# First expert pass on rows of the first eight tiles, five routing groups, and another order of attention's loads

## The diff under test

The routing groups become five, (0, 4, 8, 12, 15, 18), and the first two hold tiles 0 to 7. The front tiles of unit 0 hold rows of those eight tiles alone: after group 1 the running count of expert 0 is raised to 256 where it is lower, so that its later rows get ranks of 256 or more, and slots between stay unfilled. The register read and the conditional wait before the front loads go. Both passes of unit 0 now cover all eight chunks; the eighth was a full five-tile product before. The last group's choice, counts and places move between the first pass's products, and the 21 keep-clock products go. Weight chunks 6 and 7 are loaded and split after attention. In attention the loads of q and k go out one tile ahead of those of k and v, and `k_dec` has two buffers.

```diff
+KEPT = FRONT[0] * BLK
-GROUPS = (0, 4, 9, 14, 18)
+GROUPS = (0, 4, 8, 12, 15, 18)
+EARLY = GROUPS[2]
-SCATTER_AT = {10: (0,), 11: (1,), 12: (2,), 13: (3,), 15: (4, 5), 16: (6,), 17: (7, 8)}
-SPLIT_AT = {4: 0, 5: 1, 8: 2, 9: 3, 10: 4, 13: 5, 15: 6, 18: 7}
+SCATTER_AT = {10: (0,), 11: (1,), 12: (2,), 13: (3,), 14: (4,), 15: (5,), 16: (6,), 17: (7,)}
+ZERO_AT = {t: t - 3 for t in range(3, 3 + E)}
+SPLIT_AT = {4: 0, 5: 1, 8: 2, 9: 3, 12: 4, 16: 5}
...
@@ sync, attention @@
-                if t >= 3:
-                    sp.wait_ge(out_done, t - 2)
-                    sp.wait_ge(u_done, updates(t - 2))
-                sp.dma_start(qk_sb[t % 3][:, :, :, :], qk[t]).then_inc(qk_in[t % 3], 16)
...
+            def load_qk(t):
+                if t >= 3:
+                    sp.wait_ge(scores_done, 2 * (t - 2))
+                    sp.wait_ge(q_dec_done, updates(t - 3) + (1 if (t - 3) % CB == CB - 1 else 0))
+                sp.dma_start(qk_sb[t % 3][:, :, :, :], qk[t]).then_inc(qk_in[t % 3], 16)
+            def load_kv(t):
+                if t >= 3:
+                    sp.wait_ge(out_done, t - 2)
+                    sp.wait_ge(u_done, updates(t - 2))
+                sp.dma_start(kv_sb[t % 3][:, :, :], kv[t]).then_inc(kv_in[t % 3], 16)
...
+            for t in range(3, NT):
+                load_kv(t)
+                if t + 1 < NT:
+                    load_qk(t + 1)
...
                 if t + 1 in SPLIT_AT:
                     load_chunk(SPLIT_AT[t + 1], SPLIT_AT[t + 1])
...
-                if t in (6, 7, 8, 9):
-                    zero_tail(2 * t - 12)
-                    zero_tail(2 * t - 11)
+                if t in ZERO_AT:
+                    zero_tail(ZERO_AT[t])
+            load_chunk(FE - 2, FE - 2)
@@ sync, first unit @@
-            sp.wait_ge(need_done, 1)
-            enough = nc.sync.value_load(meta[0:1, META_NEED:META_NEED + 1], min_val=1, max_val=2)
-            sp.wait_ge(rows_early, 16 * 2 * GROUPS[2])
-            sp.sem_inc(passed_sp, 1)
-            sp.wait_ge(rows_filled, enough)
-            sp.sem_inc(passed_sp, 1)
+            sp.wait_ge(rows_early, 16 * 2 * EARLY)
             for j in range(FRONT[0]):
                 load_rows(j, 0)
-            sp.wait_ge(rows_filled, 2)
+            load_chunk(FE - 1, FE - 1)
+            sp.wait_ge(rows_filled, 1)
@@ scalar @@
             for s in range(NT + 2):
                 step(s)
-            softplus(NG - 1)
...
-            relu_first(0, 0)
-            act.wait_ge(g_ready, 1)
-            nc.scalar.activation(gate2[:, 0:NT], g_a[:, :], ACT.Exp).then_inc(g_done_exp, 1)
-            for f in range(1, FE - 1):
+            for f in range(FE):
                 relu_first(f, 0)
+                if f == 2:
+                    split_high(FE - 2, w_hi, (FE - 2) * CHUNK)
+                if f == 3:
+                    split_high(FE - 1, w_hi, (FE - 1) * CHUNK)
+                if f == 4:
+                    act.wait_ge(g_ready, 1)
+                    nc.scalar.activation(gate2[:, 0:NT], g_a[:, :], ACT.Exp).then_inc(g_done_exp, 1)
...
@@ vector @@
                 if k == 1:
...
+                    first = before_sum[0:1, hi * E:hi * E + 1]
+                    link(ts(hole[0:1, :], bank[0:1, TOTALS:TOTALS + 1], -1.0, float(KEPT), ALU.mult, ALU.add))
+                    link(stt(first, hole[0:1, :], 0.0, first, ALU.max, ALU.add))
...
-            first_choice(NG - 1)
-            second_choice(NG - 1)
-            sum_picks(NG - 1)
-            place_rows(NG - 1)
...
+            first_choice(NG - 1)
             for j in range(FRONT[0]):
                 x_low(0, j)
             h_low_first(0, 0)
...
+            second_choice(NG - 1)
+            sum_picks(NG - 1)
+            h_low_first(1, 0)
+            place_rows(NG - 1)
+            tt(g_a[:, :], top[:, 1, :], top[:, 0, :], ALU.subtract).then_inc(g_ready, 1)
+            for f in range(2, FE):
                 h_low_first(f, 0)
...
@@ tensor @@
             pe.wait_ge(split_done, 1)
-            keep_clock(21)
-            count(NG - 1)
...
             for j in range(FRONT[0]):
                 transpose_x(0, j)
             keep_clock(8)
             first1(0, 0)
-            for f in range(1, FE - 1):
+            first1(1, 0)
+            first2(0, 0)
+            first1(2, 0)
+            count(NG - 1)
+            first2(1, 0)
+            for f in range(3, FE):
                 first1(f, 0)
                 first2(f - 1, 0)
...
```

More of the change, by code:

```diff
@@ L40 @@
 FRONT = (2, 3)
-NU_MAX = (2 * TOK - E) // UN + E
+KEPT = FRONT[0] * BLK
+NU_MAX = (2 * TOK + KEPT - E) // UN + E
 NU = NU_MAX + NU_MAX % 2
-NV = E * ((TOK - 1) // UN + 1)
+NV = E * ((TOK + KEPT - 1) // UN + 1)
 NBT = NU * TPU
@@ L68 @@
 PER_TURN = 1.0 / (2.0 * np.pi)
-GROUPS = (0, 4, 9, 14, 18)
+GROUPS = (0, 4, 8, 12, 15, 18)
 NG = len(GROUPS) - 1
[L73 to L78, removed]
-SCATTER_AT = {10: (0,), 11: (1,), 12: (2,), 13: (3,), 15: (4, 5), 16: (6,), 17: (7, 8)}
-SPLIT_AT = {4: 0, 5: 1, 8: 2, 9: 3, 10: 4, 13: 5, 15: 6, 18: 7}
+EARLY = GROUPS[2]
+GMAX = 4
+SOFT_AT = {6: 0, 10: 1, 14: 2, 17: 3}
+FIRST_AT = {6: 0, 10: 1, 14: 2, 17: 3}
+SECOND_AT = {7: 0, 11: 1, 15: 2, 18: 3}
+COUNT_AT = {8: 0, 12: 1, 16: 2, 18: 3}
+PLACE_AT = {9: 0, 13: 1, 17: 2, 19: 3}
+SCATTER_AT = {10: (0,), 11: (1,), 12: (2,), 13: (3,), 14: (4,), 15: (5,), 16: (6,), 17: (7,)}
+ZERO_AT = {t: t - 3 for t in range(3, 3 + E)}
+SPLIT_AT = {4: 0, 5: 1, 8: 2, 9: 3, 12: 4, 16: 5}
 LAST_ORDER = (0, 8, 9, 10, 11, 12, 13, 14, 1, 2, 3, 4, 5, 6, 7, 15)
@@ L83 @@
 TOTALS = RANKS + GMAX * E
-META_V, META_LAST, META_NEED = NU, 2 * NU, 2 * NU + 1
+META_V, META_LAST = NU, 2 * NU
 TABLES = {}
@@ L158, in build @@
         sin_ready = keep("sin_ready", [P, 1])
-        meta = keep("meta", [1, 2 * NU + 2], I32)
+        meta = keep("meta", [1, 2 * NU + 1], I32)
         def tab(name, rows=P):
@@ L172, in build @@
             q_dec = [keep(f"q_dec{i}", [P, PAIRS, C], F32, st) for i in range(2)]
-            k_dec = keep("k_dec", [C, DM], F32, st)
+            k_dec = [keep(f"k_dec{i}", [C, DM], F32, st) for i in range(2)]
             state = keep("state", [P, PAIRS, D], F32, st)
@@ L177, in build @@
             wg = keep("wg", [P, KD_TILES, 2 * E], F32, st)
-            used = ATTN_W + 3 * 2 * DM + 3 * 2 * DM + 2 * DM + DM + DM // 2 + 3 * 2 * DM + 2 * DM + KD_TILES * 2 * E
+            used = -(-ATTN_W // 8) * 8 + 3 * 2 * DM + 3 * 2 * DM + 2 * DM + 2 * DM + DM // 2 + 3 * 2 * DM + 2 * DM + KD_TILES * 2 * E
             keep("below_rows", [P, 2 * RING * CHUNK + TPU * DM - used], F32, st)
             half_rows = 2 * KD_TILES * UN // DM
[L181 to L184, removed]
+            x_sb = [keep(f"x_sb{i}", [C, DM], F32, st) for i in range(EARLY)]
+            keep("below_late_rows", [P, (half_rows - EARLY) * DM], F32, st)
+            x_sb += [keep(f"x_sb{i}", [C, DM], F32, st) for i in range(EARLY, NT)]
+            keep("below_routing", [P, (half_rows - (NT - EARLY)) * DM + 4 * UN], F32, st)
             def grid(name, n=GMAX * E, dt=F32):
@@ L206, in build @@
             odd = grid("odd", 1)
-            need = grid("need", 1)
+            hole = grid("hole", 1)
         wide = ctx.enter_context(ExitStack())
@@ L246, in build @@
         picked_done, counted, ranked, pos_done = sem("picked_done"), sem("counted"), sem("ranked"), sem("pos_done")
-        need_done, meta_done, g_ready, g_done_exp = sem("need_done"), sem("meta_done"), sem("g_ready"), sem("g_done_exp")
+        meta_done, g_ready, g_done_exp = sem("meta_done"), sem("g_ready"), sem("g_done_exp")
         y_pos_done = sem("y_pos_done")
@@ L293, in logit_bank @@
         def logit_bank(k):
-            return ps[6 + k % 2]
+            return ps[7 - k % 2]
         def walk_mlp(eng, step, tail=0):
@@ L320, in steps_before @@
         def steps_before(g):
-            return FE * g + FE - 1
+            return FE * g + FE
         def w_at(f):
@@ L340, in y_wait @@
         def y_wait(eng, g, j):
-            if j < TPU - 1:
-                eng.wait_ge(y_ready, (TPU - 1) * g + j + 1)
+            if isinstance(g, int) and g == 0 and j < FRONT[0]:
+                eng.wait_ge(p2_done, 2 * FE - 1)
+            elif j < TPU - 1:
+                eng.wait_ge(y_ready, (TPU - 1) * g + j)
             else:
@@ L350, in y_wait_last @@
             if j < front - 1:
-                eng.wait_ge(y_ready, (TPU - 1) * last + j + 1)
+                eng.wait_ge(y_ready, (TPU - 1) * last + j)
             elif j == front - 1:
@@ L354, in y_wait_last @@
             elif j < TPU - 1:
-                eng.wait_ge(y_ready, (TPU - 1) * last + j)
+                eng.wait_ge(y_ready, (TPU - 1) * last + j - 1)
             else:
@@ L378, in zero_tail @@
                              zeros_sb[:, :].unsqueeze(1).to_broadcast((BLK, KD_TILES, P))).then_inc(x_zero, 16)
-            for t in range(NT):
+            def load_qk(t):
[4 more added lines that the diff above has]
+            def load_kv(t):
                 if t >= 3:
@@ L383, in _ @@
```

(110 more changed lines are left out.)

5 lines of the change are left out of this document (removed).

## What the kernel has to compute

```python
def _attn_ref(q, k, v):                      # (4, 8, 576, 64)
    scores = scale * np.matmul(q, k.transpose(0, 1, 3, 2))
    Dmat = np.where(rel >= 0, gamma[:, None, None] ** rel[None, :, :], 0.0)
    return np.matmul(scores * Dmat[None, :, :, :], v)

def _moe_ref(x, w_gate, w_noise, noise, w1, w2):   # N, D, E, F = 2304, 512, 8, 1024
    logits = x @ w_gate
    noise_scale = np.log1p(np.exp(x @ w_noise))
    noisy_logits = logits + noise_scale * noise
    top2 = np.argpartition(-noisy_logits, 2, axis=1)[:, :2]
    ...                                            # top2_w: softmax over the two
    for e in range(E):
        for k in range(2):
            mask = top2[:, k] == e
            h = np.maximum(x[mask] @ w1[e], 0.0)
            out[mask] += top2_w[mask, k, None] * (h @ w2[e])

def _moe2_ref(x, w_in, w_out):                     # 512 -> 2048 -> 512
    h = x @ w_in
    return (h * np.cos(h)) @ w_out
```

## The kernel as it stood

| | |
|---|---|
| time, median of 3 runs | 1031.11 us (1026.94 to 1033.59) |
| the profiled execution: its time, its span | 1025.96 us, 1023.9 us |
| PE busy | 986.2 us (96% of the span), 6133 matmuls |
| DVE, ACT, POOL busy | 478.5, 422.8, 117.9 us |
| mean DMA rate | 119 GB/s |

### Its profile

The page is one execution under the profiler, slowest core; times in us unless marked ns, Lnnn a source line. Parts: engine busy times, 40 slices in busy tenths (PEclk is TensorE's granted clock), DMA queues, the critical chain, the costliest instruction groups (busy, mean ns, idle before and its releaser), DMA issues.

```text
span 1023.9 us, 17316 instructions
## 1 busy us (share of the span) xinstructions
PE 986.2 (96%) x6133; PEld 889.9 (87%) x6133; DVE 478.5 (47%) x906; ACT 422.8 (41%) x774; POOL 117.9 (12%) x122
## 2 busy tenths in 40 slices
PE   8979869999999999999999999999999999999997
PEld 7868768989898989989899988999999999999996
DVE  3667434433333333333333456555555555555554
ACT  1433313423333333332334346555555455555554
POOL 3356620000000000000000033101100001010000
PEclk9989979999999999999999999999999999999999
DMA  8887443444517253442623454010101010111000
GB/s 340 272 284 284 171 179 93 134 155 133 197 61 251 77 190 138 153 175 93 225 92 120 160 174 144 21 52 21 42 31 41 20 51 21 50 23 38 31 0 31
DMA packets 64358, 122.02 MB, mean 119 GB/s; under 512 B 5696, under 2 KB 31552, under 8 KB 64320
## 3 DMA queue, kind: packets, MB, share of 16 engines
q1 hardware_dynamic: 58080, 101.05, 29.3%
q0 software_dynamic: 6240, 20.45, 6.0%
HBM read 83.73 MB, written 37.75 MB: 119 GB/s over the span
## 4 chain that ended last, share of the span: by engine, by line
PE 83%; DMA 5%; DVE 5%; issue 3%; SPq 2%; ACT 1%; POOL 1%; ACTq 0%; DVEq 0%; POOLq 0%
PE ps L1422 19%; PE ps L1441 19%; PE ps L1266 15%; PE ps L1284 14%; PE ps L1314 3%; PE ps L1302 2%; DMA qk<-qk 2%; PE ps L1252 2%; DMA gath<-x_slots 2%; PE ps L1371 2%; PE ps L1383 1%; DMA y_slots<-y_sb 1%; PE ps L1197 1%; PE ps L1174 1%; PE ps L1220 1%
## 5 line engine op out<-in xcount | busy, mean ns | idle before, releaser
L1266 PE MATMUL ps<-xs,w_hi 128*128 (+1 forms) x800 | 186.6, 312 | 0.0
L1008 DVE TENSOR_TENSOR w_lo<-raw,w_hi 128x1024 fp32r<-128x1024 f32 x48 | 58.8, 1225 | 170.6 <-ACT w_hi L650 170.6
L1266 PEld LDWEIGHTS ps<-xs,w_hi 128*128 128x128 f32 x800 | 135.8, 188 | 0.9
L1422 PE MATMUL ps<-x_hi,w_hi 128*128 (+1 forms) x384 | 130.8, 341 | 0.1
L1422 PE MATMUL ps<-x_hi,w_lo 128*128 (+1 forms) x384 | 129.1, 336 | 0.0
L1422 PE MATMUL ps<-x_lo,w_hi 128*128 (+1 forms) x384 | 129.1, 336 | 0.0
L1266 PE MATMUL ps<-xs,w_lo 128*128 (+1 forms) x400 | 123.7, 309 | 0.0
L773 ACT ACTIVATE turns<-ps 128x384 f32<-128x384 f32 x96 | 47.2, 491 | 184.7 <-PE ps L1422 183.9
L1124 DVE TENSOR_SCALAR turns<-turns 128x384 f32<-128x384 f32 x96 | 37.2, 388 | 167.8 <-ACT turns L773 167.8
L1441 PE MATMUL ps<-w_hi,g_hi 128*128 128x512 f32 x288 | 112.6, 391 | 2.0 <-DVE g_lo L1135 2.0
L1441 PE MATMUL ps<-w_hi,g_lo 128*128 128x512 f32 x288 | 113.3, 393 | 0.0
(11 more groups left out here) (168 smaller groups left out, 1655.5 us busy)
## 6 DMA issues: line engine op xcount, KB each, us to landing
raw<-weights SPq DMA_DIRECT2D x80, 512.0 KB
y_slots<-zeros_sb SPq DMA_DIRECT2D x42, 256.0 KB, 3.8
gath<-x_slots SPq DMA_DIRECT2D x40, 256.0 KB, 3.4
y_slots<-y_sb SPq DMA_DIRECT2D x40, 256.0 KB, 2.1
qk<-qk SPq DMA_DIRECT2D x18, 512.0 KB
kv<-kv SPq DMA_DIRECT2D x18, 512.0 KB, 6.2
out<-out_sb SPq DMA_DIRECT2D x18, 256.0 KB, 2.1
x_slots<-zeros_sb SPq DMA_DIRECT2D x8, 256.0 KB, 6.0
```

Of the source, the lines that this page charges most:

```text
L1008: tt(w_lo[:, at], raw[:, f % 2, :], w_hi[:, at].bitcast(F32), ALU.subtract).then_inc(split_done, 1)
L1266: last_one = nc.tensor.matmul(ps[5 + half][:, 0:HALF], w[:, at:at + P], xs[:, bass.ds(g % 2, 1), a, k, half * HALF:(half + 1) * HALF].rear ...
L1422: last_one = nc.tensor.matmul(h_bank(f)[:, 0:TB], w[:, cols], a[:, bass.ds(par, 1), k, :].rearrange("p a s -> p (a s)"), start=k == 0 and ...
```

## Measured

Change in run time: -1.5%.

The changed kernel takes 1012.93 us (median of 4 runs, 1012.63 to 1016.21) against 1029.03 us before in the same comparison (1026.53 to 1033.59). The ratio is 0.9846, 95% interval 0.9801 to 0.9891. The profiled executions lie closer together, 1012.63 us (span 1010.7) against 1025.96 us (span 1023.9), because the profile of before is one of its fastest runs and that kernel's runs spread over 1025.8 to 1034.6 us.

What follows compares the result with a forecast made beforehand. TensorE, busy almost throughout, was taken to set the time where attention enters the first expert unit; 5 us (attention) plus 7 us (hand-over) made 12 us off 1031.11, so 1019 us, with 1009 to 1030 holding it 8 times in 10.

Steps and rivals of the forecast that it cites:

- The wait at the ReLU moves earlier, neither gone nor longer: First expert unit: TensorE's 7.99 us wait for ScalarE's first ReLU shifts earlier with the rest, its length unchanged.
- 7 us at the hand-over, by transposing at once: Between attention and first real product: 12.1 us shrink to about 4, 1 us lost to routing between products, 7 us saved.
- 5 us in attention, by asking for q and k ahead: Attention: loading q and k one tile ahead saves about 5 us, the larger of two waits (5.65 and 5.80 us).
- Matrix work is the same: First expert unit: the eighth chunk is only cut in two and three tiles, so matrix work does not change.
- The rival to the slower side: Hand-over gives nothing; late rows cost some 10 us after the first pass, swallowing attention's 5: 1036 us; over 1% slower 0.07.

## Looking back

### Why the time was forecast nearly right, and by the wrong terms

**The time.** 1019 us was forecast, in a range of 1009 to 1030, from 5 us saved in attention and 7 us at the hand-over, and 1012.93 us was measured. The direction and the place (between attention and the first expert unit) held. Neither term came as it was reasoned, and a step that the forecast took to be worth nothing carried the larger part of the gain, so that it is in part luck that the sum came within 6.1 us of the measured time.

**The main cause: a long unbroken row of scatters on GpSimd delays ScalarE and VectorE, TensorE waits for them, and the change cuts the row.** Before, 18 scatters follow each other from 114.72 to 137.17 us, one each 1.26 us, and in them ScalarE's first ReLU starts 8.5 us after its products ended (12.21 us idle) and TensorE waits 7.99 us. The change makes three groups of the late rows and moves the last group's ranks behind the first ReLUs, so that GpSimd has to wait for ranks twice, and its late scatters fall into rows of eight, six and six. The product behind the first ReLU starts at 125.82 instead of 134.69 us, and the first pass is over 12.2 us earlier like for like. That it is the cut was tried four ways. With two waits of 2 us that cut the row of the kernel before into three of six, and nothing else changed, that kernel took 1018.65 us against 1030.02, 11.4 us less. With the last routing put back ahead of the first pass in the changed kernel, two rows joined to one of twelve, ScalarE was 8.00 us idle ahead of the ReLU (4.3 us beyond its products), and the kernel took 1021.32 us; with that row cut again it took 1016.71 us. With the late scatters held back, in the kernel before until the second ReLU or in the changed one until the front tiles were split, the pauses moved into the later row with them (11.66 and 15.70 us of idle ScalarE there, 8.0 and 6.2 us of them beyond its products), and the kernels took 1028.82 and 1022.49 us.

A measure that leaves attention out is the time from its last output products to the second pass: 51.5 us before, 44.4 with the row of before cut, 41.3 in the changed kernel, or 38.5 without the chunk part that it does more. So the cut alone gives 7.1 of 12.9 us there; the other 5.8 belong to the rest of the new hand-over and were not divided further.

**"The wait at the ReLU moves earlier, neither gone nor longer."** This is the step that failed. The wait was read as a fixed delay of ScalarE, since the profile names no release for it ("issue"); what it shared with every other such pause was the row of scatters beneath it. In the changed kernel TensorE has no wait for the first ReLU where it had 7.99 us. What is left of the pauses lies in the row of eight at the end of attention, where ScalarE and VectorE idle 5.02, 3.68 and 7.64 us.

**"7 us at the hand-over, by transposing at once."** Without the 21 fillers and the counts in front, the first real product was to start about 7 us earlier, and on top of attention's gain. It started 0.9 us earlier (122.89 against 123.80 us), because of those pauses. With the late scatters held until the front tiles were split, it started at 113.63 us, 10.2 us earlier, of which 2.4 us are attention's in that profile. So the term was there and well sized, but the scatters have to run at some time, and in one row of 20 they took it back.

**"5 us in attention, by asking for q and k ahead."** TensorE's waits for q and k, 5.65 and 5.80 us in the chain before, did go; from 50 to 75 us it was busy 22.15 us instead of 19.58. In the two main profiles the lead is lost by 100 us: attention's last output products started at 107.44 us against 106.75. Between profiles of the same attention code this start varies by more than that. With the attention of before it was 106.75, 109.09 and 109.39 us in three kernels (as it was, late scatters held, row cut), with the changed one 107.44, 104.28, 104.31 and 104.80 us in four. The means are 108.4 and 105.2 us, so attention gave about 3.2 us, and not by the order of loads: with the old order in the changed kernel the products started at 105.98 us and the kernel took 1010.47 us, no more than with the new one. Whether the two weight chunks that left attention or the new groups gave it was not tried. In the changed kernel's trace the lead goes here:

```profile
69.79 4.03 DVE L820 TENSOR_TENSOR w_lo<-raw,w_hi 128x1024 fp32r<-128x1024 f32 x1 [2.62 <-ACT w_hi L608]
70.45 1.28 POOL L549 TENSOR_TENSOR q_dec<-qk,attn_table 128x512 f32<-128x512 f32 x1
...
71.69 1.04 POOL L557 TENSOR_TENSOR k_dec<-kv,attn_table 128x512 f32<-128x512 f32 x1
...
76.79 2.08 PE L1194 MATMUL ps<-qk 64*128 64x128 f32 x16 [2.96 <-DVE ret L909]
```

VectorE's split of a weight chunk, 1.23 us elsewhere, takes 4.03 us while GpSimd multiplies; TensorE waits 2.96 us for VectorE, and then its sixteen score products take 2.08 instead of 1.16 us: the lower of its two clock levels, 1.2 GHz, after it had idled. The changed kernel with held scatters has the same split (4.01 us) and the same wait (2.95 us), but its score products still took 1.16 us. Its granted clock was 0.86 in that stretch instead of 0.66:

```profile
75.00:100.00 25.00, 20.20 (x268) 18.22 (x270) 16.70 (x43) 8.76 (x15) 16.90 (x17) 0.86 0.66 233
```

and its last output products started at 104.31 us, 2.4 us ahead of before.

So what differs between these two profiles is not that wait but how long the clock stays low after it. The Trainium skill, "SBUF — State Buffer", section "SBUF: two separate sides", says that VectorE and GpSimd share a port pair under an exclusive lock, and that a VectorE operation with two inputs in SBUF meets it against a GpSimd operation that reads SBUF. The 4.03 us agree with that in kind: the split's record spans GpSimd's two products and ends 1.09 us after the second of them.

**"Matrix work is the same."** This held: the last layer began at 594.9 instead of 608.1 us, 13.2 us earlier, as much as the spans differ. From the second pass to there the changed kernel takes 446.2 us and the kernel before 449.9, and 2.76 us of the difference is the part of the eighth chunk that was already done.

**The rival to the slower side** had the ReLU wait stay at 133.79 us and late rows miss the second pass. Neither came: the last scatter was issued at 138.54 us, and the second pass began at 148.74 us with a wait of 1.41 us for the split of x.

**What stays open.** By profiles the cut of the kernel before is worth less (spans 1018.6 against 1023.9 us) than by medians (11.4 us). The profile of before took 1025.96 us, where that kernel's runs reach from 1025.8 to 1034.6 us, and the one with the cut 1020.70 us, the longest of its four (from 1016.47 us). Attention alone, the same code in both, came to its last output products 2.6 us earlier in the first. How scatters delay another engine inside the chip was not shown. One candidate is late instructions: the Trainium skill, "Runtime: NRT & Kernel Launch", section "Instruction fetch mechanics", says that engines fetch their instructions by DMA in blocks of 16 KiB, and the page of the profile has 25 such transfers (0.41 MB) on queue 8. The traces speak against it as far as they reach: before, from 118 to 146 us, where both long waits lie, packets stand on queues 0 and 1 alone and no transfer of instructions among them, and the same holds from 102 to 118 us in the changed kernel and from 112 to 148 us in the one with held scatters. Whether the length of a row counts or the number of scatters in flight was not separated either, as the cut waited for landings.

### What to carry to other kernels

When ScalarE and VectorE pause with no releaser named, look at what GpSimd issues beneath them, and try a gap in a long row of indirect DMAs before moving any work: two waits of 2 us gave 11.4 us here, where the whole rewrite gave 16.1. Moving such a row only moves the pauses with it. A wait closed by a prefetch is to be followed to the end of its stage, and over more than one profile: here the waits for q and k went, and the order of loads gave nothing, while the end of attention varied by 3.2 us between profiles of the same code.

### What the runs showed of the hardware

- How late ScalarE or VectorE started after the TensorE product that it needed had ended, by the length of the row of scatters (1.26 us apart) that it fell in, with its whole idle time in brackets: rows of six 1.9 and 2.1 us (2.85, 4.46); eight 7.0 (7.64); twelve 4.3 (8.00); eighteen 8.5 and 8.0 (12.21, 11.66); twenty 7.9 on VectorE and then 6.2 on ScalarE (9.31, 15.70). Rows of six cost about 2 us and longer ones 4 to 8.5 us; beyond eight the single pause does not simply grow with the row. The ends of products are modelled in the profile.
- TensorE itself went on in such a row as long as its inputs were there: in the kernel before, its 24 products from 123.80 to 126.70 us ran through while ScalarE did not start.
- After its 7.99 us wait TensorE did six products in 2.93 us that take 1.37 to 1.40 us otherwise, at a granted clock of 0.50 from 134 to 139 us, so a pause costs more than its own length.
